# Start of a fused attention and feed-forward kernel: reciprocals by half, keys turned before scores, row picking in two single-pass parts, low parts of steps 8 to 15 regrouped

**Profiler page.** How to read it: one execution, slowest core, us unless ns; L and a number is a source line. 1 busy time by engine, 2 the same in 40 slices (tenths; PEclk the granted TensorE clock), 3 DMA queues, 4 the chain that set the end, 5 groups by cost and what they waited for, 6 DMA issues and landing times.

```text
span 883.2 us, 16813 instructions
## 1 busy us (share of the span) xinstructions
PE 873.2 (99%) x6836; PEld 731.4 (83%) x6836; DVE 496.1 (56%) x920; ACT 298.2 (34%) x571; POOL 73.6 (8%) x80
## 2 busy tenths in 40 slices
PE   8989999999999999999999999999999999999998
PEld 6989888888888888888888888888888888888886
DVE  8798786666566656542142654455454454444443
ACT  4543232323323322322344433323333323332322
POOL 8340000000000000000156300000000000000000
PEclk9999999999999999999999999999999999999999
DMA  8674322323222221300233200200200200200101
GB/s 233 186 198 122 94 68 60 91 52 91 70 75 87 50 51 55 90 10 10 72 95 102 89 1 1 72 1 0 72 1 1 72 0 1 72 1 0 37 1 36
DMA packets 50428, 53.48 MB, mean 61 GB/s; under 512 B 8880, under 2 KB 44080, under 8 KB 50352
## 3 DMA queue, kind: packets, MB, share of 16 engines
q1 hardware_dynamic: 47232, 39.39, 16.0%
q0 software_dynamic: 2560, 12.58, 4.8%
q10 hardware_dynamic: 560, 0.43, 0.1%
HBM read 38.62 MB, written 9.44 MB: 54 GB/s over the span
## 4 chain that ended last, share of the span: by engine, by line
PE 97%; POOL 1%; DVE 1%; ACT 0%; issue 0%; DVEq 0%; POOLq 0%
PE h_ps L1053 15%; PE o_ps L1068 15%; PE h_ps L1055 15%; PE h_ps L1054 15%; PE o_ps L1070 15%; PE o_ps L1069 15%; PE s_ps L997 2%; PE s_ps L929 1%; PE a_ps L940 1%; PE s_ps L1023 1%; PE h_ps L1078 1%; POOL w_lo L520 1%; PE a_ps L969 0%; PE s_ps L969 0%; PE h_ps L969 0%
## 5 line engine op out<-in xcount | busy, mean ns | idle before, releaser
L848 DVE TENSOR_TENSOR g_lo<-g,g_hi 128x512 fp32r<-128x512 f32 (+1 forms) x208 | 135.4, 651 | 233.6 <-ACT g_hi L623 98.6
L1053 PE MATMUL h_ps<-x_hi,w_hi 128*128 128x512 f32 (+1 forms) x624 | 236.5, 379 | 2.5 <-POOL w_lo L520 2.2
L1068 PE MATMUL o_ps<-g_hi,w_hi 128*128 128x512 f32 (+1 forms) x624 | 234.4, 376 | 0.0
L1070 PE MATMUL o_ps<-g_hi,w_lo 128*128 128x512 f32 (+1 forms) x624 | 232.7, 373 | 0.0
L1069 PE MATMUL o_ps<-g_lo,w_hi 128*128 128x512 f32 (+1 forms) x624 | 232.7, 373 | 0.0
L1055 PE MATMUL h_ps<-x_hi,w_lo 128*128 128x512 f32 (+1 forms) x624 | 232.7, 373 | 0.0
L1054 PE MATMUL h_ps<-x_lo,w_hi 128*128 128x512 f32 (+1 forms) x624 | 232.6, 373 | 0.0
L1053 PEld LDWEIGHTS h_ps<-x_hi,w_hi 128*128 128x128 f32 x624 | 117.3, 188 | 24.1 <-POOL w_lo L520 3.0
L1068 PEld LDWEIGHTS o_ps<-g_hi,w_hi 128*128 128x128 f32 x624 | 117.5, 188 | 21.4
L1070 PEld LDWEIGHTS o_ps<-g_hi,w_lo 128*128 128x128 f32 x624 | 117.5, 188 | 20.9
L1055 PEld LDWEIGHTS h_ps<-x_hi,w_lo 128*128 128x128 f32 x624 | 117.4, 188 | 20.9
(11 more groups left out here) (106 smaller groups left out, 464.2 us busy)
## 6 DMA issues: line engine op xcount, KB each, us to landing
w_raw<-w_layers POOLq DMA_DIRECT2D x32, 384.0 KB, 4.1
q_k_decay<-qkd SPq DMA_DIRECT2D x32, 224.0 KB, 4.1
x_raw<-x_mid SPq DMA_DIRECT2D x6, 768.0 KB, 5.9
x_mid<-y_out SPq DMA_DIRECT2D x5, 768.0 KB, 4.2
q_k_decay<-qkd SPq DMA_DIRECT2D x16, 227.5 KB, 3.2
q_k_decay<-qkd SPq DMA_DIRECT2D x32, 112.0 KB, 2.7
v_t<-v_pairs SPq DMA_DIRECT2D x16, 192.0 KB, 4.2
x_raw<-y_pair SPq DMA_DIRECT2D x64, 48.0 KB, 1.9
```

Of the source, the lines that this page charges most:

```text
L848: nc.vector.tensor_tensor(g_lo[:, j % G_SLOTS, 0:n], g[:, s, 0:n], g_hi[:, j % G_SLOTS, 0:n].bitcast(F32), ALU.subtract).then_inc(g_lo_rea ...
L1053: mm(ps, w_hi[:, m, cols], x_hi[:, blk % 2, k, 0:n], start=(k == 0), stop=False)
L1068: mm(ps, w_hi[:, m, cols], g_hi[:, s, 0:n], start=(m == 0), stop=False)
L1070: last = mm(ps, w_lo[:, m, cols], g_hi[:, s, 0:n], start=False, stop=(m == STEPS - 1))
```

**Starting point.**

| | us |
|---|---|
| median of 3 runs | 886.15 (885.93 to 886.58) |
| the profiled execution's own time | 884.96 |
| span of its profile | 883.2 |
| PE busy in the span | 873.2 (99%) |
| DVE busy | 496.1 (56%) |
| ACT busy | 298.2 (34%) |
| POOL busy | 73.6 (8%) |

**Task.**

```python
def _attn_ref(q, k, v, alpha):                 # q, k, v, alpha: (4, 8, 768, 48), float32
    for t in range(S):
        state = alpha[:, :, t, :, None] * state + np.einsum('bhd,bhe->bhde', k[:, :, t], v[:, :, t])
        y[:, :, t] = np.einsum('bhd,bhde->bhe', q[:, :, t], state)

x = y.transpose(0, 2, 1, 3).reshape(3072, 384)
h = x @ w_in;  x = np.maximum(0.01 * h, h) @ w_out            # 384 -> 2048 -> 384
h = x @ w_in2
out = np.where(h > 0, h, np.exp(np.minimum(h, 0)) - 1) @ w_out2
```

**Change tried.** Seven things are changed. (1) The reciprocals of a job are taken by half of every segment, the later half first, where they were taken by unit. (2) POOL's scaling for the first two jobs is four operations a job instead of six, and the keys are finished one operation before the queries; PE turns the keys before it makes the scores, and job 1's keys are turned and its states updated before its scores. (3) The warm-up matmuls on PE go from 13 to 11 at the start, and the five between the first jobs' steps are gone. (4) The results of the first two jobs are split into high and low parts before the picks, and picked in two single-pass sets of matmuls, high and low, into banks of their own; before, one set worked on float32. (5) DVE's order at the start is changed. (6) In the first block the low parts of slices 9, 10, 13, 14 are POOL's (before: 8, 9, 12, 13), and the others from 4 up DVE's; slice 8 is cast in slot 3 and the later slices as before or one slot later or earlier as listed; the loads that follow slices 9 and 13 are issued after the low part of the next slice. (7) Five of the splits of x stand in other slots.

```diff
-    CAST_AT = {0: 6, 1: 7, 4: 8, 5: 9, 6: 10, 7: 11, 8: 12, 9: 13, 10: 14, 11: 15}
-    POOL_LOWS = {0: None, 1: None, 2: None, 3: None, 8: 5, 9: 6, 12: 9, 13: 10}
+    CAST_AT = {0: 6, 1: 7, 3: 8, 4: 9, 5: 10, 6: 11, 7: 12, 8: 13, 9: 14, 10: 15}
+    POOL_LOWS = {0: None, 1: None, 2: None, 3: None, 9: 5, 10: 6, 13: 9, 14: 10}
-    DVE_LOWS = {0: (4, 5), 1: (6,), 2: (7,), 7: (10,), 8: (11,), 11: (14,), 12: (15,)}
+    LOADS_HELD = (9, 13)
+    DVE_LOWS = {0: (4, 5), 1: (6,), 2: (7,), 4: (8,), 7: (11,), 8: (12,), 12: (15,)}
+    SPLITS_LATER = {(1, 0, 0): 11, (2, 0, 0): 19, (2, 0, 1): 24, (2, 0, 2): 24, (2, 1, 0): 25}
...
+            def scale_keys(d):
...
                 nc.gpsimd.tensor_tensor(K[:, :, 0, :], K[:, :, 0, :], F[:, :, 0, 0:HALF], ALU.mult).then_inc(prepared, 1)
                 nc.gpsimd.tensor_tensor(Q[:, :, 1, :], Q[:, :, 1, :], F[:, :, 1, 1:SEG], ALU.mult).then_inc(prepared, 1)
-                for u in range(2):
-                    of = slice(u * UNIT, (u + 1) * UNIT)
-                    pool.wait_ge(inverted, 2 * d + u + 1)
-                    nc.gpsimd.tensor_tensor(K[:, of, 1, :], K[:, of, 1, :], G[:, of, 1, 1:SEG],
-                                            ALU.mult).then_inc(prepared, 1)
-                    nc.gpsimd.tensor_tensor(Q[:, of, 0, :], Q[:, of, 0, :], G[:, of, 0, 0:HALF],
-                                            ALU.mult).then_inc(prepared, 1)
+                pool.wait_ge(inverted, 2 * d + 1)
+                nc.gpsimd.tensor_tensor(K[:, :, 1, :], K[:, :, 1, :], G[:, :, 1, 1:SEG], ALU.mult).then_inc(prepared, 1)
+
+            def scale_queries(d):
+                Q, G = halves(q_of(d)), halves(decay_of(d))
+                pool.wait_ge(inverted, 2 * d + 2)
+                nc.gpsimd.tensor_tensor(Q[:, :, 0, :], Q[:, :, 0, :], G[:, :, 0, 0:HALF], ALU.mult).then_inc(prepared, 1)
...
-            for i in range(W_SLOTS):
-                load(i)
-                if i in (1, 3):
-                    scale(i // 2)
+            load(0)
+            load(1)
+            scale_keys(0)
+            scale_queries(0)
+            scale_keys(1)
+            load(2)
+            load(3)
+            scale_queries(1)
             for i in range(LAYERS * STEPS):
                 split(i)
-                load_next(i)
+                if i - 1 in LOADS_HELD:
+                    load_next(i - 1)
+                if i not in LOADS_HELD:
+                    load_next(i)
...
+            def make_high_y(d):
+                act.wait_ge(y_ready, d + 1)
+                nc.scalar.copy(first_y(x_hi, d, 1), result_of(d, 1))
+                nc.scalar.copy(first_y(x_hi, d, 0), result_of(d, 0)).then_inc(y_copied, 1)
...
             make_picks()
             copy_turned(0)
             cast_weights(0, 0)
+            copy_turned(1)
             cast_weights(1, 0)
-            copy_turned(1)
             cast_weights(2, 0)
+            make_high_y(0)
             cast_weights(3, 0)
-            for d in range(FIRST_JOBS):
-                copy_y(d)
+            make_high_y(1)
             for k in PICK_ORDER:
                 cast_picked(k)
...
-            def split_picked(k):
-                dve.wait_ge(x_hi_ready, PICK_ORDER.index(k) + 1)
-                nc.vector.tensor_tensor(x_lo[:, 0, k, 0:UT], picked_x(k), x_hi[:, 0, k, 0:UT].bitcast(F32),
-                                        ALU.subtract).then_inc(x_split, 1)
+            def make_low_y(d):
+                dve.wait_ge(y_copied, d + 1)
+                for half in (1, 0):
+                    low = nc.vector.tensor_tensor(first_y(x_lo, d, half), result_of(d, half),
+                                                  first_y(x_hi, d, half).bitcast(F32), ALU.subtract)
+                low.then_inc(y_low_ready, 1)
+
+            def copy_picked(k):
+                dve.wait_ge(low_picked, PICK_ORDER.index(k) + 1)
+                nc.vector.tensor_copy(x_lo[:, 0, k, 0:UT], picked_low(k)).then_inc(x_split, 1)
...
-            for d in range(FIRST_JOBS):
-                scan_decay(d)
-                invert(d, 0)
-                invert(d, 1)
-            for d in range(FIRST_JOBS):
-                chain_decays(d)
+            scan_decay(0)
+            chain_decays(0)
+            invert(0, LATER)
+            invert(0, EARLIER)
+            scan_decay(1)
+            invert(1, LATER)
+            chain_decays(1)
+            invert(1, EARLIER)
             dve.wait_ge(masks_ready, MASKS_MADE)
-            for d in range(FIRST_JOBS):
-                mask_scores(d)
-                carry_state(d)
+            mask_scores(0)
+            carry_state(0)
+            carry_state(1)
+            mask_scores(1)
+            make_low_y(0)
             scan_decay(2)
-            invert(2, 0)
+            make_low_y(1)
             for k in PICK_ORDER:
-                split_picked(k)
-            invert(2, 1)
+                copy_picked(k)
+            invert(2, LATER)
+            make_low(0)
+            invert(2, EARLIER)
             chain_decays(2)
-            make_low(0)
...
-            warm_up(13)
+            warm_up(11)
             pe.wait_ge(masks_ready, IDENT_MADE)
+            turn_keys(0)
             score(0)
-            turn_keys(0)
-            warm_up(2)
             update_states(0)
-
-            warm_up(2, o_ps[2])
+            turn_keys(1)
+            update_states(1)
             score(1)
-            turn_keys(1)
-            warm_up(1, a_ps)
-            update_states(1)
             attend(0)
             attend(1)
             pe.wait_ge(picks_made, 1)
+
             pe.wait_ge(y_copied, 1)
-            pick_rows(0, 0)
-            pick_rows(0, 1)
+            pe.wait_ge(y_low_ready, 1)
+            for x, to, done in ((x_hi, picked_high, picked), (x_lo, picked_low, low_picked)):
+                pick_rows(0, 0, x, to, done)
+                pick_rows(0, 1, x, to, done)
             pe.wait_ge(y_copied, 2)
-            pick_rows(1, 2)
-            pick_rows(1, 1)
+            pick_rows(1, 2, x_hi, picked_high, picked)
+            pick_rows(1, 1, x_hi, picked_high, picked)
+            pe.wait_ge(y_low_ready, 2)
+            pick_rows(1, 2, x_lo, picked_low, low_picked)
+            pick_rows(1, 1, x_lo, picked_low, low_picked)
```

More of the change, by code:

```diff
@@ L67, in feed_forward_on_attention @@
     IDENT_MADE, MASKS_MADE = 2, 8
+    EARLIER, LATER = 0, 1
     MOVES = 5
@@ L169, in feed_forward_on_attention @@
             for i in range(n if layer == 0 else 1):
-                if layer == 0:
+                if (blk, i, k) in SPLITS_LATER:
+                    slot = SPLITS_LATER[blk, i, k]
+                elif layer == 0:
                     slot = min(ATTEND_SLOT[2 * (first + i) + (1 if k else 0)] + 3, STEPS * blk - LAG - 1)
@@ L216, in feed_forward_on_attention, with first_y_of, first_y @@
         y_pair = sb("y_pair", [ROWS, 2, QK])
-        pick = x_raw[0:ROWS].rearrange("p k t -> p (k t)")[:, 0:len(PICKS) * P].rearrange("p (i c) -> p i c", c=P)
+        pick = g_hi[0:ROWS].rearrange("p s t -> p (s t)")[:, 0:len(PICKS) * P].rearrange("p (i c) -> p i c", c=P)
+        def first_y_of(x, d):
+            return x[0:ROWS, 1].rearrange("p k t -> p (k t)")[:, d * QK:(d + 1) * QK]
+        def first_y(x, d, half):
+            return first_y_of(x, d).rearrange("p (i r t) -> p i r t", i=GROUPS, r=2)[:, :, half, :]
         h_ps = [bank(f"h_ps{i}") for i in range(2)]
@@ L246, in feed_forward_on_attention @@
         picked = sem("picked")
+        low_picked = sem("low_picked")
+        y_low_ready = sem("y_low_ready")
         y_ready = sem("y_ready")
@@ L297, in prepared_after @@
         def prepared_after(d):
-            return sum(6 if e < FIRST_JOBS else 4 for e in range(d + 1))
+            return 4 * (d + 1)
         def q_of(d):
@@ L346, in scores_of, with picked_high, picked_low @@
             return (scores if d % 2 == 0 else part)[:, head, 0:HQ]
-        def picked_x(k):
+        def picked_high(k):
             return (s_ps[0], s_ps[1], a_ps)[k][:, 0:UT]
+        def picked_low(k):
+            return (h_ps[1], o_ps[2], o_ps[0])[k][:, 0:UT]
         def attends_with_next(d):
@@ L527, in load_next @@
                     load(i + W_SLOTS)
-            def scale(d):
+            def scale_keys(d):
                 F, G = halves(running[:, d % 2, :]), halves(decay_of(d))
@@ L582, in copy_y @@
                     act.wait_ge(scores_ready, d + 2)
-                if FIRST_JOBS <= d < 2 * FIRST_JOBS:
-                    act.wait_ge(picked, KT)
                 wait(act, x_moved[d % 2], 16 * MOVES * (d // 2 - 1))
@@ L657, in make_picks @@
                 made.then_inc(picks_made, 1)
+            def make_high_y(d):
+                act.wait_ge(y_ready, d + 1)
+                nc.scalar.copy(first_y(x_hi, d, 1), result_of(d, 1))
+                nc.scalar.copy(first_y(x_hi, d, 0), result_of(d, 0)).then_inc(y_copied, 1)
             def cast_picked(k):
                 act.wait_ge(picked, PICK_ORDER.index(k) + 1)
```

(48 more changed lines are left out.)

**Estimate beforehand.** PE, busy for 99% of the span, was taken to bound the kernel. Gains of 1.0 (start) + 2.2 (low parts) - 0.3 (full DVE) = 2.9 us took 886.15 to 883.2 us, 8 times in 10 within 881.2 to 885.6.

**Outcome.** The kernel needs nearly the same time, 0.39% less.

The changed kernel takes 882.58 us (median of 8 runs, 881.81 to 884.64) beside 886.16 us before (8 runs); the ratio is 0.9961, 95% interval 0.9952 to 0.997. The profiled execution took 882.45 us, with a span of 880.5 us, 2.7 us under the span before. The page of the changed kernel: span, busy PE, granted clock by slice, and the chain that ended last by engine.

The account below looks back on a forecast made before the run.

Parts of the forecast that it names:

- the start gains 1.0 us: Before the third tile's first product: cheaper picks, half given back by four more DVE subtractions, gain about 1 us.
- cheaper picks: At the start: 16 float32 records at about 0.25 us become 16 single-pass matmuls at some 0.12, about 2 us off PE.
- an earlier end of the first jobs: At the start, DVE's scan of job 2 (18.85 us before): its order and halved reciprocals change little, 0.3 us.
- the strongest way to slower: Without warm-up matmuls at 15.50 us PE idles, the clock drops for some 10 us, costing 5 to 6: about 888.5 us.
- regrouping ends PE's 2.2 us of waits for low parts: Slices 8 and 12 go to DVE, POOL's are needed a slot later, so PE's three waits, 2.2 us, should go.
- 0.3 us comes back as late work on a full DVE: DVE is busy for 9.76 us between 50 and 60 us, so 0.3 us may be lost to later states.

**Why the prediction was right.**

The main cause of the gain is two edits together: the regrouping of the low parts of the weights (what is left of a slice when its rounded high part is taken off) between VectorE (DVE) and GpSimd (POOL), and the later slots of five splits of x (the casts and subtractions that make a layer input's high and low part). The rest of the change, the new start, adds nothing that these runs can tell from zero. The kernel before with only these two edits takes 883.12 us beside 886.68 us (ratio 0.9964, 0.9952 to 0.9976), as much as the whole change (882.58 beside 886.16 us, ratio 0.9961), and the changed kernel with these two undone takes 886.49 us beside 886.68 us (ratio 0.9999). The forecast was 883.2 us, and the measured 882.58 us lies close. But that is in part luck: the forecast's sum had a gain at the start that did not come (1.0 us), and left out the moved splits, which brought 0.2 us and 0.8 us in two places.

The times below are of a mark that shows PE's progress once per job, the start of ACT's copy of a job's turned keys. Each is from one profile, and profiles of the same start differ by 0.4 to 0.9 us at job 2; distances from job to job later on agree far better.

- Forecast: the start gains 1.0 us, by cheaper picks and an earlier end of the first jobs. This term failed: job 2 stands at 34.48 us against 34.08 us before. Two things ate the gain. First, without the seven warm-up matmuls (two at the start, five between the first jobs' steps) the granted clock fell to 0.50 to 0.55 from 15 to 25 us; with all of them put back it stayed at 1.00 and job 2 came 0.75 us sooner. Second, DVE takes both reciprocals of job 2 (1.77 us each) after the picks and not the first of them beside the picks. With the clock up, the picks were cheaper as forecast: from the first pick to the first product of the layer 2.28 us passed against 3.37 us before (3.58 us at the low clock), and PE began its first second product at 26.09 us against 27.33 us before, 1.24 us earlier. Yet job 2's copy was only 0.35 us earlier (33.73 against 34.08), for PE then waited 0.7 us on DVE's scaling of job 2. The halved reciprocals, the keys turned first and the picks were not tried one by one.
- Forecast, as the strongest way to slower: the clock drops and gives back 5 to 6 us. The drop came true and the size was wrong. The missing warm-up matmuls gave PE 1.5 us back (job 1's keys are copied at 13.02 us without them and at 14.52 us with them), and by the first second product the changed kernel was 1.38 us behind (27.47 against 26.09 us): the low clock cost some 2.9 us there (2.7 to 3.1 us over the four kernels that have this start and the low clock). By job 2 a net 0.75 us was left, since with the clock up PE waits for DVE instead, and 0.7 us in the span (880.5 to 879.8 us); the times, 882.58 and 882.29 us, do not show it. In the kernel before, with float32 picks, the same cut of warm-ups costs 2.8 us of time (889.40 to 886.57) and 4.1 us at job 2.
- Forecast: regrouping ends PE's 2.2 us of waits for low parts. Right in kind: none is left, and PE is busy for 9.90 of the 10 us from 50 to 60 where it was 8.04. But the regrouping is worth 1.2 us with the splits moved (40.33 to 39.13 us from job 2 to job 5) and 2.1 us without (41.42 to 39.33). Of this 0.8 us, between jobs 2 and 3, comes with the regrouping alone; the rest, mostly between jobs 3 and 4, is from a stall that moving the splits cures too. In the traces it is block 1's split of x, which stood beside POOL's low part of slice 12: its subtraction took 1.90 us in place of 0.42, the low part 3.23 us in place of 1.84. All five splits were moved together, so that this one did it is read from the traces and not tried alone.
- Not in the forecast, which put nothing on them and gave no reason: the moved splits of x. They gain 0.2 us up to job 5 with the new grouping (1.1 us with the old, 41.42 to 40.33), and 0.8 us before job 7, where they no longer stand ahead of DVE's scaling.
- Forecast: 0.3 us comes back as late work on a full DVE. The marks show 0.51 us between jobs 4 and 5. In every kernel with the regrouping, the moved splits or both, the copies of jobs 4 and 5 are 12.62 to 12.84 us apart, against 12.15 us before (12.49 us with the new start alone). The trace of the changed kernel shows most of it at block 1's first product: DVE starts its next scan 0.71 us after job 4's copy (0.19 us before), splits x as much later, and PE waits 0.24 us for that low part of x; from that product to the next second product 1.59 us pass against 1.18 us before. No run tried this by itself.

By the marks the parts add up: +0.40 (start) - 2.81 (stalls between jobs 2 and 4) + 0.51 - 0.80 = -2.70 us, and the spans differ by 2.7 us. The medians of the times differ by 3.6 us. The profiled execution of the kernel before was a quick one: 39 executions of it timed with the experiments have their median span at 883.6 us, 3.1 us over the 880.5 us of the changed kernel's eight. The other 0.5 us lies outside the span (2.4 us of each execution against 1.95 us), where no trace shows it.

**What to carry to other kernels.**

An elementwise operation on VectorE set beside one on GpSimd can lengthen either or both, so a GpSimd operation that looks too slow in a trace (3.23 us for 1.84) is a question about its neighbour: move the neighbour before handing the work to another engine. Two edits can cure the same stall, and then undoing one alone shows too little; undo both, and do both alone. Filler matmuls may be holding TensorE's clock, so before they go, look at the granted clock of the stretch and at which engine ends the wait behind it. Count the fillers' own time against the clock that they hold.

**What the runs showed of the hardware that was not expected.**

With PE busy for 3.13 of 5 us between 10 and 15 us, mostly in bursts of small matmuls, the granted clock fell to 0.50; with the fillers put back (11 to 13 at the start, and five between the first jobs' steps) it stayed at 1.00. The stretch at the lower level (about 14.5 to 24.5 us in the changed kernel, 13 to 26.5 us in the kernel before without its fillers) cost a net 0.75 us in the first case (single-pass picks, DVE close behind) and 4.1 us in the second (float32 picks, 3.78 us in place of 1.99) at the same mark.

A DVE operation with two inputs in SBUF that begins beside POOL's low part of the weights was not over before it, whatever its size: chunk_decay, 112x2 elements and 0.10 us elsewhere, took up to 0.87 us and ended 0.01 to 0.03 us after POOL's operation; the subtraction g_lo, 0.41 us elsewhere, took 0.60 to 1.41 us and ended 0.27 to 0.30 us after it. Subtractions beside it with one input in PSUM (the x_lo of the start of the kernel before) kept their 0.42 us. POOL's operation took 1.80 to 1.86 us in these cases, as it does beside a reciprocal (one input). Only where the cast and then the subtraction of block 1's split both began inside it did POOL's operation grow too, to 3.23, 3.24 and 3.25 us in the three kernels that have it; what lengthens it there is not shown, since a cast alone (0.52 us in place of 0.23) left it at 1.84 us.
